# Keys and removal vectors by token: read from memory and multiplied by turned decays, instead of turning two scaled tiles

## What was changed

The array kb_in is new: it holds k and b unscaled with tokens on partitions, in the layout of the tile kb, filled with zeros beyond the 40 elements. Each step loads its 512 KB straight into kb once the matmuls y of the step before have read the old contents (p_y). ScalarE copies the decays from suf into xf (af), TensorE turns that one tile into bank P_C (ft), and VectorE multiplies kb by it in place (kb). The two turned tiles and their eight copies of 64x160 go. The scan S0 moves from stage 7 to stage 11, S1 from 9 to 13, S2 from 9 to 11, S3 from 11 to 13, S4 from 13 to 14; ak moves from stage 10 to 8 and s0 from 8 to 10.

```diff
+        rf, rl_b, yt_b, after_f = xf, x_b, n_b, xf
...
-        SLOT = ("z P", "u", "P", "s", "sum ru", "P", "y", "decay S0 P O0", "s0", "S1 S2 P O1", "ak", "S3 P O2", "rv", "S4 P", "bt kt P", "")
+        SLOT = ("z P", "u", "P", "s", "sum ru", "P", "y af", "decay ft P O0", "ak", "kb P O1", "s0", "S0 S2 P O2", "rv", "S1 S3 P", "S4 P", "")
...
+            def load_kb(g):
+                if g >= 1:
+                    sp.wait_ge(p_y, g)
+                sp.dma_start(kb[:, :, :, :], kb_in[g]).then_inc(kb_landed, 16)
...
                 if kind == "scatter":
                     if x == 0:
+                        if g + 1 < NS:
+                            load_kb(g + 1)
                         if g + 2 < NS:
                             load_r(g + 2)
...
             load_vt(0)
+            load_kb(0)
             load_st(1)
...
                     pe.wait_ge(e_s0, ends(g))
+                    pe.wait_ge(e_kb, g + 1)
                     tiles(P_C, v, r[g % 2]).then_inc(p_rv, 1)
-                if kind == "bt":
-                    pe.wait_ge(e_ak, g + 1)
-                    turned(P_D, st[g % 2][:, 0, :, :]).then_inc(p_bt, 1)
-                if kind == "kt":
-                    pe.wait_ge(e_rv, g + 1)
-                    turned(P_C, st[g % 2][:, 1, :, :]).then_inc(p_kt, 1)
+                if kind == "ft":
+                    pe.wait_ge(af_ok, g + 1)
+                    pe.wait_ge(e_ru, g)
+                    turned(P_C, after_f).then_inc(p_ft, 1)
                 if kind == "s0":
                     pe.wait_ge(t0_ok, g)
+                    pe.wait_ge(e_kb, g + 1)
...
-                if kind == "bt":
-                    act.wait_ge(p_bt, g + 1)
-                    for h in range(2):
-                        for par, rows in enumerate(HALF):
-                            final = copy(kb[HALF[1 - h], h, par::2, 0:D], pt(P_D)[rows, h::2, 0:D])
-                    final.then_inc(e_bt, 1)
+                if kind == "af":
+                    act.wait_ge(suf_ok, g + 1)
+                    act.wait_ge(p_u, 2 * g)
+                    copy(after_f[:, :, :], after).then_inc(af_ok, 1)
...
-                if kind == "kt":
-                    dve.wait_ge(p_kt, g + 1)
-                    for h in range(2):
-                        for par, rows in enumerate(HALF):
-                            final = nc.vector.tensor_copy(kb[HALF[h], h, par::2, 0:D], pt(P_C)[rows, h::2, 0:D])
-                    final.then_inc(e_kt, 1)
+                if kind == "kb":
+                    dve.wait_ge(p_ft, g + 1)
+                    dve.wait_ge(kb_landed, 16 * (g + 1))
+                    for par, rows in enumerate(HALF):
+                        turned = bank[P_C][rows, :].rearrange("p (j h c) -> p h j c", j=NJ, h=2)[:, :, :, 0:D]
+                        for rr in HALF:
+                            some = kb[rr, :, par::2, 0:D]
+                            final = nc.vector.tensor_tensor(some, some, turned, ALU.mult)
+                    final.then_inc(e_kb, 1)
```

More of the change, by code:

```diff
@@ L39, with recurrence_and_experts @@
 SCATS = 10
-def recurrence_and_experts(nc, a_in, bk, wdec, rv_in, vt_in, w1, w2, w3, wo1, wi2, wo2, out):
+def recurrence_and_experts(nc, a_in, bk, kb_in, wdec, rv_in, vt_in, w1, w2, w3, wo1, wi2, wo2, out):
     with ExitStack() as ctx:
@@ L82, in recurrence_and_experts @@
         n_b, x_b, xt_b, t_b = (sb(n, [PB, NPP, C], BF16) for n in ("n_b", "x_b", "xt_b", "t_b"))
-        rf, rl_b, yt_b = xf, x_b, n_b
+        rf, rl_b, yt_b, after_f = xf, x_b, n_b, xf
         zt, ut, s0 = (sb(n, [PB, NPP, C]) for n in ("zt", "ut", "s0"))
         ys = ut
+        after = suf[:, 2:].rearrange("p (n c) -> p n c", n=NPP)[:, :, 0:C]
         x_t = sb("x_t", [PB, KT, NT])
@@ L135, in recurrence_and_experts @@
         rf_ok, rl_ok, p_yt, e_yt = (sem(n) for n in ("rf_ok", "rl_ok", "p_yt", "e_yt"))
-        p_ak, e_ak, p_rv, e_rv, p_bt, e_bt, p_kt, e_kt = (sem(n) for n in ("p_ak", "e_ak", "p_rv", "e_rv", "p_bt", "e_bt", "p_kt", "e_kt"))
+        p_ak, e_ak, p_rv, e_rv, af_ok, p_ft, e_kb, kb_landed = (sem(n) for n in ("p_ak", "e_ak", "p_rv", "e_rv", "af_ok", "p_ft", "e_kb", "kb_landed"))
         p_z, e_z, p_u, e_u, p_s, e_s, t0_ok, p_s0, e_s0 = (sem(n) for n in ("p_z", "e_z", "p_u", "e_u", "p_s", "e_s", "t0_ok", "p_s0", "e_s0"))
@@ L151, in recurrence_and_experts @@
         PREP = PREP + [("x0", 0), ("r", 0), ("yt", 0), ("c", 0)]
-        SLOT = ("z P", "u", "P", "s", "sum ru", "P", "y", "decay S0 P O0", "s0", "S1 S2 P O1", "ak", "S3 P O2", "rv", "S4 P", "bt kt P", "")
-        CHAIN, NEXT = ("z", "u", "s", "sum", "ru", "y", "decay"), ("s0", "ak", "rv", "bt", "kt")
+        SLOT = ("z P", "u", "P", "s", "sum ru", "P", "y af", "decay ft P O0", "ak", "kb P O1", "s0", "S0 S2 P O2", "rv", "S1 S3 P", "S4 P", "")
+        CHAIN, NEXT = ("z", "u", "s", "sum", "ru", "y", "decay"), ("s0", "ak", "rv", "af", "ft", "kb")
         SCALE, SCATTER = ("S0", "S1", "S2", "S3", "S4"), ("O0", "O1", "O2")
@@ L398, in scale @@
             def scale(g, part):
-                after = suf[:, 2:].rearrange("p (n c) -> p n c", n=NPP)[:, :, 0:C]
                 b, k = (st[g % 2][:, i, :, :] for i in range(2))
@@ L564, in chain @@
                 if kind == "z":
-                    pe.wait_ge(e_kt, g + 1)
+                    pe.wait_ge(e_kb, g + 1)
+                    pe.wait_ge(e_rv, g + 1)
                     pe.wait_ge(e_ak, g + 1)
@@ L576, in chain @@
                     pe.wait_ge(e_x, NX * (g + 1))
-                    pe.wait_ge(e_bt, g + 1)
+                    pe.wait_ge(e_ak, g + 1)
                     tiles(P_D, zt, xf).then_inc(p_u, 1)
@@ L645, in run @@
                     pe.wait_ge(s_const, NC_FIRST)
-                if kind in ("n", "seed", "t", "g", "x0", "r", "yt", "c", "ak", "rv", "bt", "kt", "s0"):
+                if kind in ("n", "seed", "t", "g", "x0", "r", "yt", "c", "ak", "rv", "ft", "s0"):
                     prepare(kind, g, x)
@@ L761, in clear @@
                 nc.vector.memset(s0[:, :, :], 0.0)
-                for t in (kb, tv):
-                    nc.vector.memset(t[:, :, :, D:C], 0.0)
+                nc.vector.memset(tv[:, :, :, D:C], 0.0)
                 for h, rr in enumerate(HALF):
@@ L776, in scale @@
                         dve.wait_ge(scaled, 2 * g)
+                        dve.wait_ge(af_ok, g)
                     nc.vector.memset(one[:, :, 0:1], 1.0).then_inc(one_ok, 1)
@@ L899, in token_rows, with by_token @@
         return _np.stack([_np.ascontiguousarray(h).reshape(NS, PB, NPP, D) for h in (t[:, :, ::-1], t)], axis=1)
+    def by_token(k, b):
+        k, b = (t.reshape(BP, 2, NP, 2, NCH, C, D).transpose(0, 4, 3, 5, 1, 2, 6).reshape(NS, 2, C, NPP, D) for t in (k, b))
+        t = _np.stack([_np.stack([k[:, 0], b[:, 1]], axis=2), _np.stack([b[:, 0], k[:, 1]], axis=2)], axis=1)
+        return _np.pad(t, [(0, 0)] * 5 + [(0, C - D)]).reshape(NS, PB, 2, NPP, C)
     x = {k: _np.asarray(v) for k, v in inputs.items()}
@@ L904 @@
         "bk": _np.stack([steps(x[n], 0.0) for n in "bk"], axis=2),
+        "kb_in": by_token(x["k"], x["b"]),
         "wdec": _np.pad(steps(x["w"], 1.0), [(0, 0)] * 3 + [(1, 0)]),
```

## The computation

```python
for t in range(S):                                    # S = 768, state: B x H x 40 x 40
    y[:, :, t] = np.einsum('bhd,bhde->bhe', rt, state)
    Sa = np.einsum('bhde,bhe->bhd', state, at)
    state = state * wt[:, :, None, :] - np.einsum('bhd,bhe->bhde', Sa, bt) + np.einsum('bhd,bhe->bhde', vt, kt)
x = y.transpose(0, 2, 1, 3).reshape(B * S, H * D)     # 3072 x 320
h = np.maximum(np.maximum(x @ w1, x @ w2), x @ w3)    # 320 -> 768
x = h @ w_out                                         # 768 -> 320
h = x @ w_in2                                         # 320 -> 2048
out = (h * np.tanh(softplus(h))) @ w_out2             # 2048 -> 320
```

## Baseline

| | before |
|---|---|
| time, median of 3 runs | 1203.55 us (1201.51 to 1206.28) |
| profiled execution: time, span | 1202.61 us, 1200.6 us |
| TensorE busy | 1146.6 us (95%) |
| VectorE busy | 565.8 us (47%) |
| ScalarE busy | 565.1 us (47%) |
| GpSimd busy | 496.4 us (41%) |
| share of the 16 DMA engines, packets | 28.0% |
| turning matmuls (L496) | 192, eight in each of 24 steps |

### Its profile

How to read it: one execution, slowest core, us unless ns; L and a number is a source line. 1 busy time by engine, 2 the same in 40 slices (tenths; PEclk the granted TensorE clock), 3 DMA queues, 4 the chain that set the end, 5 groups by cost and what they waited for, 6 DMA issues and landing times.

```text
span 1200.6 us, 49322 instructions
## 1 busy us (share of the span) xinstructions
PE 1146.6 (95%) x22128; PEld 1066.9 (89%) x22128; DVE 565.8 (47%) x962; ACT 565.1 (47%) x1348; POOL 496.4 (41%) x559
## 2 busy tenths in 40 slices
PE   4777999999999999999999999999999999999998
PEld 3667999999999999998999999999999999999888
DVE  5665634644544544552563463463454454443120
ACT  2653355356345445445435526535534634543515
POOL 6663146137137226316316415513703712721706
PEclk9988999999999999999999999999999999999999
DMA  6553124123222323313313313312422222320302
GB/s 187 151 153 98 45 83 116 45 67 91 69 74 79 90 59 78 105 56 75 102 50 85 104 40 89 110 46 67 109 57 77 81 81 64 85 51 15 87 14 66
DMA packets 99569, 96.08 MB, mean 80 GB/s; under 512 B 50976, under 2 KB 82464, under 8 KB 98976
## 3 DMA queue, kind: packets, MB, share of 16 engines
q1 hardware_dynamic: 99360, 92.94, 28.0%
HBM read 85.03 MB, written 3.93 MB: 74 GB/s over the span
## 4 chain that ended last, share of the span: by engine, by line
PE 92%; DVE 4%; issue 1%; ACT 1%; POOL 0%; DMA 0%; ACTq 0%; DVEq 0%
PE bank L598 35%; PE bank L466 20%; PE bank L639 14%; PE bank L621 8%; PE bank L483 3%; PE bank L490 3%; PE bank L506 2%; PE bank L496 2%; PE bank L544 2%; PE bank L572 2%; DVE t_b L811 2%; ACT x_b L660 0%; DVE room L875 0%; DVE suf L779 0%; POOL x_b L435 0%
## 5 line engine op out<-in xcount | busy, mean ns | idle before, releaser
L447 POOL TENSOR_TENSOR gl<-room,gh 128x256 fp32r<-128x256 f32 x192 | 147.9, 772 | 168.8 <-ACT room L740 168.2
L811 DVE TENSOR_TENSOR t_b<-bank,level 128x512 bf16<-128x512 f32 x120 | 82.6, 688 | 238.8 <-PE bank L466 238.8
L453 POOL TENSOR_TENSOR wl<-room,wh 128x320 fp32r<-128x320 f32 x192 | 170.1, 886 | 15.5 <-ACT wh L660 13.9
L660 ACT ACTIVATE x_b<-bank 128x512 bf16<-128x512 f32 x120 | 71.8, 598 | 151.2 <-PE bank L466 150.7
L598 PE MATMUL bank<-x_hi,w_hi 128*128 128x256 f32 x648 | 118.8, 292 | 6.5 <-issue 5.1
L639 PE MATMUL bank<-wh,gh 128*128 128x320 f32 x384 | 121.9, 317 | 0.0
L740 ACT ACTIVATE gh<-bank 128x256 fp32r<-128x256 f32 x192 | 73.9, 385 | 101.6 <-PE bank L598 100.9
L639 PE MATMUL bank<-wl,gh 128*128 128x320 f32 x384 | 118.3, 308 | 0.0
L639 PE MATMUL bank<-wh,gl 128*128 128x320 f32 x384 | 118.2, 308 | 0.0
L598 PE MATMUL bank<-x_hi,w_in_hi 128*128 128x256 f32 x576 | 115.3, 308 | 0.9 <-DVE x_hi L880 0.9
L875 DVE TENSOR_TENSOR room<-bank,room 128x256 f32<-128x256 f32 x144 | 60.9, 423 | 113.8 <-PE bank L598 113.7
(11 more groups left out here) (120 smaller groups left out, 2470.5 us busy)
## 6 DMA issues: line engine op xcount, KB each, us to landing
room<-wo SPq DMA_DIRECT2D x192, 160.0 KB, 2.3
st<-bk SPq DMA_DIRECT2D x24, 512.0 KB, 4.1
dec<-wdec SPq DMA_DIRECT2D x24, 260.0 KB, 3.5
ak<-a_in SPq DMA_DIRECT2D x48, 128.0 KB, 4.1
r<-rv_in SPq DMA_DIRECT2D x24, 256.0 KB, 2.9
v<-rv_in SPq DMA_DIRECT2D x24, 256.0 KB, 3.1
tv<-vt_in SPq DMA_DIRECT2D x48, 80.0 KB, 2.7
vu<-vt_in SPq DMA_DIRECT2D x48, 80.0 KB, 2.7
```

Of the source, the lines that this page charges most:

```text
L447: pool.tensor_tensor(gl[:, n % M2 % GT, :], gr[:, n % GR, :], gh[:, n % M2 % GT, :], ALU.subtract).then_inc(gl_ok, 1)
L453: pool.tensor_tensor(wl[:, n % WS, :], wr[:, n % WR, :], wh[:, n % WS, :], ALU.subtract).then_inc(wl_ok, 1)
L660: return nc.scalar.activation(o, i, ACT.Copy, scale=scale)
L811: nc.vector.tensor_tensor(t_b[:, :, :], pt(P_T), wide(level_mask[x]), ALU.mult).then_inc(e_t, 1)
```

## A guess before measuring

The prediction took TensorE, busy for 95% of the span, to set the time. From 1203.5 us it took off 10.7 for turnings removed and added 1 for the load in odd steps: about 1194 us, range 1188 to 1205.

## Measured

The kernel now needs 3.2% more time.

The changed kernel took 1242.97 us (1241.05 to 1245.25, four runs) against 1203.85 us before: a ratio of 1.0323, 95% interval 1.03 to 1.0345. It became slower by 39 us.

What follows compares the result with a forecast made beforehand.

Steps and rivals of the forecast that it cites:

- the later scans still end before the next step's first matmul needs them: Scans moved to later stages: claimed to finish before the next step's first matmul needs their results; no size given.
- ScalarE and VectorE are both 47% busy and can take such sums: VectorE's four multiplications of 64x320 replacing four small copies: about 2.0 us, claimed to fit on engines 47% busy.
- Four multiplications: VectorE's multiplications of 64x320, replacing four small copies: put at about 2.0 us, since two of 40x320 took 0.98 us.
- The saving: TensorE's stream: four of eight turning matmuls go, 0.47 us per step, 10.7 us over 23 steps.
- no new wait opens: TensorE's stream: condition under which a removed instruction shortens the kernel by the time it held the stream.
- The load, named as the strongest way to a slower kernel: Load into kb landing in 6.5 us, holding VectorE 2.3 us in eleven odd steps: about 1218 us; slower-outcome chance 0.10.
- the sum: Whole kernel: 1203.5 us minus 10.7 for turnings plus about 1 for the load in odd steps, about 1194 us.

## Afterwards

### Why the prediction was wrong

**The main cause.** The prediction forecast 1194 us and the kernel took 1242.97. The cost is the work that the change put into stage 13 on two engines that were far from full: VectorE's second scan and GpSimd's scaling of k. The scaling of k stands there in GpSimd's queue ahead of gl, the operand for which TensorE's second expert layer waits; the queue runs in order, and the scan on VectorE holds GpSimd's instructions up as well. With these two pieces moved one stage earlier and all else of the change kept, the kernel took 1210.33 us, and the loss against the kernel before fell from 3.23% to 0.57%. The scan alone, moved one stage earlier, gave back 19 us (1223.78 us); the scaling of k alone, moved behind the expert portions, 12 us (1231.05 us).

**The step that failed** was "the later scans still end before the next step's first matmul needs them". It was given without a number, and it failed twice. In the start-up, ahead of the first expert portion, it did not hold as it stands: besides one long wait at the very beginning, which both kernels have, TensorE waited three times, 7.0 us in all, for ak, the input that VectorE multiplies by the second scan's result. The rows of TensorE's waits for ak (us in total, times, longest), before and after:

```profile
PE bank L506 <- DVE ak L791: 9.9, 1, 9.9
PE bank L515 <- DVE ak L799: 16.8, 4, 9.8
```

With the second scan alone one stage earlier these three waits are gone. In the stretch with expert portions the results did come in time, but the step asked only who reads them, not whom the moved work delays in its own queue, and there lay the larger cost. The profile before had what was needed: in stage 13 of an odd step (one with the second expert layer) GpSimd ran x_b, a piece of the recurrence, and gl back to back (starts 667.59 and 669.10 us), so an instruction put between them comes out of gl's time, whatever the engine's average. It also showed the hold-up: beside a scan, GpSimd's scaling of b took 2.11 to 2.13 us in 11 of 24 steps, in nearly all others about 1.18. In the changed kernel, with the scan and the scaling of k stretched to 2.19 and 2.13 us by taking turns, gl came 3.21 us after x_b's start instead of 1.51, and TensorE waited 0.77, 0.82 and 0.55 us for gl in one odd step, 21.1 us in all.

**"ScalarE and VectorE are both 47% busy and can take such sums"** was right as an average and gave no protection. Four multiplications took 1.97 us, as estimated (2.0). But they occupy stage 9, where the second scan had been; with all five scaling pieces (the scans and the multiplications of b, k and a) back at their old stages the waits for gl fell to 3.8 us, while TensorE's waits for t_b, VectorE's product for the next level of the recurrence, rose from 6.0 to 24.6 us and the kernel took 1239.15 us. With the new multiplication in stage 9, neither the second scan beside it nor the second scan in stage 13 keeps the old time; the two have to be placed together.

**The saving was real and mostly swallowed.** Four turnings hold TensorE's stream for 0.41 us where eight held it for 0.93, so 0.52 us a step is freed, about the 0.47 that the prediction set. Its sum of 10.7 us assumed that no new wait opens. The scaling pieces moved alone, with all eight turnings left, gave 13.9 us of waits for gl, and the whole change 21.1. Even with both pieces out of stage 13, the stretch with expert portions came out only 2.4 us shorter than before (953.7 against 956.1 us). The views of that stretch, before and with both pieces moved (stretch, its length, busy us and counts of TensorE, weight loads, VectorE, ScalarE, GpSimd, then granted clock, DMA share and GB/s), show the saving and where it went:

```profile
103.00:1059.00 956.00, 947.52 (x18520) 883.02 (x18521) 470.69 (x801) 460.00 (x1106) 378.13 (x404) 1.00 0.28 77
114.00:1068.00 954.00, 939.66 (x18440) 873.33 (x18441) 483.50 (x801) 446.83 (x1047) 372.61 (x404) 0.99 0.31 88
```

TensorE is busy for 7.9 us less, not far from the forecast, but idle for 14.3 us instead of 8.5. Of that, 3.9 us are waits for gl, about 0.4 in each of ten odd steps, where the kernel before had none: with gl again 1.51 us behind x_b on GpSimd, this fits a TensorE that, rid of the turnings ahead of it, comes to gl before it is ready.

**The load, named as the strongest way to a slower kernel, was not it.** It landed in 3.7 us (median; 5.4 at most) where 4.1 had been assumed. With 23 of the 24 loads left out, so that later steps multiply old contents, the kernel still took 1239.27 us.

**The start-up was left out of the sum.** It is the part of the profiled execution ahead of the first expert portion, 102.5 us before the change, and cost 17.5 us of the 42.9 by which the profiled span grew. There no expert portions hide a longer chain. The later scaling pieces alone, in the kernel without the load and with all eight turnings, cost 8.6 us there; the other 9.0 came with the rest of the change. The second scan in stage 13 lies between the eviction of r and the multiplication of a on VectorE, for which the next step's first matmuls wait; moving it up alone shortened the start-up by 5.8 us, and leaving the loads out by 2.7 us. With both pieces out of stage 13, 11.4 us of the start-up's loss remain. Three things stand in the traces there: TensorE waits in stage 10 of two steps for kb (4.8 us in all); it waits 5.3 us for x_b from GpSimd, where it was 1.5 before; and its granted clock, a mean between the levels 1.2 and 2.4 GHz, is lower. These are the views of the start-up by stretch, in the same columns, of the kernel before, then of the kernel with both pieces moved:

```profile
30.00:60.00 30.00, 21.66 (x728) 19.75 (x730) 19.89 (x32) 18.84 (x42) 20.49 (x18) 0.95 0.51 150
60.00:90.00 30.00, 21.76 (x694) 19.86 (x694) 19.62 (x29) 16.18 (x33) 18.16 (x16) 0.84 0.57 154
```

```profile
30.00:60.00 30.00, 20.08 (x660) 18.42 (x660) 20.00 (x30) 15.79 (x33) 20.18 (x18) 0.89 0.47 129
60.00:90.00 30.00, 21.21 (x608) 19.87 (x610) 14.96 (x24) 13.29 (x26) 16.16 (x13) 0.72 0.55 171
```

In the second stretch TensorE is busy for about as long (21.21 against 21.76 us) but gets through 608 matmuls instead of 694, at a clock of 0.72 instead of 0.84. How much of the 11.4 us is waits and how much the lower clock was not separated, and stays open.

### What to carry to other kernels

When work moves to another place on an engine that is half idle, look at what stands behind it in that engine's queue at the new place and who waits for that, not only at when its own result is needed; the busy share says nothing of this. Where a faster stretch of the bottleneck ends in a wait for another engine's product, a saving there can only lengthen the wait. Before crediting a saving, read the start-up, where nothing hides a longer chain, as a stage of its own.

### What the runs showed of the hardware

VectorE and GpSimd held each other up to nearly twice the time. Over the 24 steps GpSimd's scaling of k had a median of 1.18 us in the kernel before and 2.12 in the changed one; VectorE's second scan had 1.34 and 2.18. With both moved one stage up, the scaling of k had 1.19 again, while the scan took 1.24 us in 13 steps and about 2.16 in 11. The instructions and their data are the same in all three kernels; only when they ran, and what ran beside them, differs.
